# Two expert layers on one core: warm rounds, gate words, own-row word and low parts rearranged around the routing

## The edit

- `PARTS`, the parts in which the row one-hots are built and used, are 4, 8 and 12 tiles instead of three times 8.
- The own-row word of `id_words` is made by ScalarE in two halves of the tiles; TensorE waits for the half that a part needs.
- The warm rounds after the ranking products are 6 instead of 8 (8 transposes each). The round in the head of `moe` is gone.
- `gate_words` is laid out tile first and columns innermost, both where VectorE writes it and where TensorE reads it.
- In the first layer, VectorE makes the first two low parts of the weights before it waits for the placed ids, instead of after the gate words.

```diff
--- before.py
+++ after.py
@@ -463,7 +463,8 @@
     tag = f"m{m + 1}"
     TILES = lg.shape[1]
 
-    PARTS = [slice(n, n + TILES // 3) for n in range(0, TILES, TILES // 3)]
+    PARTS = [slice(0, TILES // 6), slice(TILES // 6, TILES // 2), slice(TILES // 2, TILES)]
+    HALVES = [slice(0, TILES // 2), slice(TILES // 2, TILES)]
     E = W.E
     SK = 1 - m
     COL = SK + E * m + m
@@ -478,7 +479,7 @@
         row_hot = sb("row_hot", [P, P, TILES], BF16)
         col_is = sb("col_is", [P, NCOL, TILES], BF16)
         pieces = sb("gate_pieces", [P, 3, TILES], BF16)
-        gate_words = sb("gate_words", [P, 3, NCOL, TILES], BF16)
+        gate_words = sb("gate_words", [P, TILES, 3, NCOL], BF16)
         id_words = sb("id_words", [P, 2, NCOL, TILES], BF16)
         at = sb("at", [P, 2, TILES], mybir.dt.int16)
         tile_word = sb("tile_word", [P, TILES], BF16)
@@ -611,13 +612,13 @@
             pe.wait_ge(made, 5)
             pe.matmul(ps_tot, ones[:], chosen[:].rearrange("p i e -> p e i"), start=True, stop=True)
             pe.matmul(ps_rank, neg_lower[:], chosen[:], start=True, stop=True).then_inc(ranked, 1)
-            stay_warm(pe, ident, ps_spare[:], 8)
+            stay_warm(pe, ident, ps_spare[:], 6)
 
             pe.wait_ge(words_made, 4)
             pe.matmul(ps_ids, ones[:], empty[:], start=True, stop=False)
             pe.wait_ge(tile_words, 1)
-            pe.wait_ge(own_words, 1)
             for n, part in enumerate(PARTS):
+                pe.wait_ge(own_words, 1 if part.stop <= HALVES[0].stop else 2)
                 pe.wait_ge(rows_ready, n + 1)
                 for i in range(part.start, part.stop):
                     ins = pe.matmul(ps_ids, row_hot[:, :, i], id_words[:, :, :, i], start=False, stop=(i == TILES - 1))
@@ -632,7 +633,8 @@
                     W.hi(act, 0, 0, n)
             act.wait_ge(words_made, 2)
             act.wait_ge(col_equal, 1)
-            act.mul(id_words[:, 1, :, :].rearrange("p c i -> p (c i)"), col_is[:].rearrange("p c i -> p (c i)"), own_word[:, 0:1]).then_inc(own_words, 1)
+            for half in HALVES:
+                act.mul(id_words[:, 1, :, half], col_is[:, :, half], own_word[:, 0:1]).then_inc(own_words, 1)
             if m == 0:
                 for n in range(W.N1, W.N):
                     W.hi(act, 0, 0, n)
@@ -703,6 +705,9 @@
             dve.tensor_copy(starts[:, 2 * E + 2:2 * E + 3], base[:, 0:1]).then_inc(starts_made, 1)
             dve.tensor_copy(starts[:, 0:E], base[:]).then_inc(starts_made, 1)
             dve.tensor_copy(starts[:, E:E + 2], tiles_incl[:, E - 1:E].to_broadcast([P, 2])).then_inc(starts_made, 1)
+            if m == 0:
+                for n in range(2):
+                    W.lo(dve, 0, 0, n)
             dve.wait_ge(starts_made, 5 if m == 0 else 4)
             dve.wait_ge(placed, 1)
             link(dve.tensor_reduce(ids[:], ps_ids.rearrange("p w c -> p c w"), AX.X, ALU.add))
@@ -1103,11 +1108,10 @@
 
             for n in range(4):
                 pe.transpose(ps_h[n][:, P * WHOLE:P * WHOLE + P], ident[:], ident[:])
-            stay_warm(pe, ident, ps_y[0][:, 0:P], 1)
             for n, some in enumerate(HALVES):
                 pe.wait_ge(gates_spread, n + 1)
                 for i in range(some.start, some.stop):
-                    ins = pe.matmul(ps_gates, row_hot[:, :, i], gate_words[:, :, :, i], start=(i == 0), stop=(i == TILES - 1))
+                    ins = pe.matmul(ps_gates, row_hot[:, :, i], gate_words[:, i, :, :], start=(i == 0), stop=(i == TILES - 1))
                 if n == 0:
                     turn_x(0, 0)
             ins.then_inc(gates_placed, 1)
@@ -1323,8 +1327,8 @@
 
             dve.wait_ge(gates_split, 5)
             for some in HALVES:
-                wide = [P, 3, NCOL, some.stop - some.start]
-                dve.tensor_tensor(gate_words[:, :, :, some], col_is[:, :, some].unsqueeze(1).to_broadcast(wide), pieces[:, :, some].unsqueeze(2).to_broadcast(wide), ALU.mult).then_inc(gates_spread, 1)
+                wide = [P, some.stop - some.start, 3, NCOL]
+                dve.tensor_tensor(gate_words[:, some, :, :], col_is[:, :, some].rearrange("p c i -> p i c").unsqueeze(2).to_broadcast(wide), pieces[:, :, some].rearrange("p w i -> p i w").unsqueeze(3).to_broadcast(wide), ALU.mult).then_inc(gates_spread, 1)
             dve.wait_ge(routed, 1)
             start_spans(dve)
 
@@ -1335,7 +1339,7 @@
                 dve.tensor_tensor(x_lo[:, :, w], ps_x[n % 2][:, 0:D].rearrange("p (c t) -> p c t", c=DC)[:, :, 0:w.stop - w.start], x_hi[:, :, w].bitcast(F32), ALU.subtract).then_inc(x_lo_done, 1)
 
             if m == 0:
-                for n in range(W.N1):
+                for n in range(2, W.N1):
                     W.lo(dve, 0, 0, n)
             for n in range(X):
                 x_low(0, n)
```

## The program it belongs to

```python
def _moe2_ref(x, w_gate, w1, w2) -> np.ndarray:
    logits = x @ w_gate
    expert_idx = np.argmax(logits, axis=1)
    probs = softmax(logits)             # max subtracted, 1e-9 added to the sum
    gate_w = probs[np.arange(N), expert_idx]
    for e in range(E):                  # E = 8, D = 384, F = 1024, N = 3072
        mask = expert_idx == e
        h = np.maximum(x[mask] @ w1[e], 0.0)
        out[mask] = gate_w[mask, None] * (h @ w2[e])
```

## Where the time went without the edit

| what | value |
|---|---|
| median of three runs | 577.31 us |
| the profiled execution, own time | 577.75 us |
| its span in the profile | 576.0 us |
| TensorE matmul busy | 543.3 us (94%) |
| VectorE busy | 381.3 us (66%) |
| ScalarE busy | 255.9 us (44%) |
| GpSimd busy | 255.5 us (44%) |
| `stay_warm` in the routings, transposes | 144 |
| `stay_warm` in the heads of `moe`, transposes | 16 |
| granted TensorE clock, 141.0 to 143.7 us | 1.00 |
| granted TensorE clock, 145.5 to 147.3 us | 0.75 |
| granted TensorE clock, 147.3 to 151.3 us | 0.50 |
| granted TensorE clock, 320.0 to 326.7 us | 1.00 |
| granted TensorE clock, 328.3 to 344.0 us | 0.50 |

### One profiled run, no edit

How to read it: one execution, slowest core, us unless ns; L and a number is a source line. 1 busy time by engine, 2 the same in 40 slices (tenths; PEclk the granted TensorE clock), 3 DMA queues, 4 the chain that set the end, 5 groups by cost and what they waited for, 6 DMA issues and landing times. The chain is left out here.

```text
span 576.0 us, 16027 instructions
## 1 busy us (share of the span) xinstructions
PE 543.3 (94%) x5527; PEld 512.8 (89%) x5528; DVE 381.3 (66%) x831; ACT 255.9 (44%) x712; POOL 255.5 (44%) x372
## 2 busy tenths in 40 slices
PE   5899999988899999999988889999999999999994
PEld 4789999977699999999976869999999999999994
DVE  5789888867588878888835517473847464737331
ACT  1233333333267656777742027262736362627230
POOL 6987778735334455444403323332433322324241
PEclk9999999997789999999998859999999999999998
DMA  9788888876357776774658514454444444111101
GB/s 155 142 166 177 163 162 166 166 258 224 108 177 243 250 247 202 219 240 125 177 176 319 155 39 155 152 160 150 153 158 156 161 142 156 51 42 47 41 2 40
DMA packets 114129, 89.59 MB, mean 156 GB/s; under 512 B 80672, under 2 KB 104931, under 8 KB 114080
## 3 DMA queue, kind: packets, MB, share of 16 engines
q1 hardware_dynamic: 105744, 73.96, 45.2%
q0 software_dynamic: 7776, 14.82, 9.4%
q10 hardware_dynamic: 560, 0.20, 0.2%
HBM read 80.44 MB, written 13.27 MB: 163 GB/s over the span
## 5 line engine op out<-in xcount | busy, mean ns | idle before, releaser
L769 DVE TENSOR_TENSOR w_lo<-w_raw,w_hi 128x384 fp32r<-128x384 f32 (+1 forms) x224 | 129.8, 606 | 4.2 <-ACT w_hi L764 3.7
L1123 PE MATMUL e_ps_h<-e_x_hi,w_hi 128*128 128x192 f32 (+3 forms) x384 | 121.1, 315 | 2.2 <-DVE e_x_lo L1335 2.2
L764 ACT CAST w_hi<-w_raw 128x384 fp32r<-128x384 f32 (+1 forms) x224 | 120.1, 566 | 4.3 <-issue 4.3
L1124 PE MATMUL e_ps_h<-e_x_lo,w_hi 128*128 128x192 f32 (+3 forms) x384 | 120.8, 315 | 0.0
L1125 PE MATMUL e_ps_h<-e_x_hi,w_lo 128*128 128x192 f32 (+3 forms) x384 | 120.8, 315 | 0.0
L1377 DVE SCALAR_TENSOR_TENSOR e_h_lo<-e_ps_h,e_h_hi 128x128 fp32r<-128x128 f32 (+1 forms) x192 | 70.2, 395 | 44.0 <-ACT e_h_hi L1279 35.0
L1123 PE MATMUL e_ps_y<-w_hi,e_h_hi 128*128 128x384 f32 x272 | 95.6, 351 | 0.0
L1125 PE MATMUL e_ps_y<-w_hi,e_h_lo 128*128 128x384 f32 x272 | 91.4, 336 | 0.0
L1124 PE MATMUL e_ps_y<-w_lo,e_h_hi 128*128 128x384 f32 x272 | 91.3, 336 | 0.0
L1123 PEld LDWEIGHTS e_ps_h<-e_x_hi,w_hi 128*128 128x128 f32 x384 | 74.3, 194 | 4.3 <-DVE e_x_lo L1335 2.9
L1124 PEld LDWEIGHTS e_ps_h<-e_x_lo,w_hi 128*128 128x128 f32 x384 | 74.2, 193 | 0.9
(11 more groups left out here) (205 smaller groups left out, 932.8 us busy)
## 6 DMA issues: line engine op xcount, KB each, us to landing
w_raw<-in_moe_w_dram SPq DMA_DIRECT2D x32, 1536.0 KB, 6.5
r_in<-in_r_dram SPq DMA_DIRECT2D x24, 192.0 KB, 3.2
k_in<-in_k_dram SPq DMA_DIRECT2D x24, 192.0 KB, 4.0
v_in<-in_v_dram SPq DMA_DIRECT2D x24, 192.0 KB, 4.0
x_rows<-rows SPq DMA_DIRECT2D x24, 192.0 KB, 3.4
w_raw<-x_rows SPq DMA_DIRECT2D x4, 768.0 KB, 8.8
e_late_x<-x_rows SPq DMA_DIRECT2D x2, 768.0 KB, 6.9
x_in<-x_rows,e_ent_in POOLq DMA_INDIRECT x33, 3.1
```

The costliest lines, as they stand in the source:

```text
L764: act.copy(self._of(self.hi1[par], self.hi2[par], n), self._of(self.raw1[par], self.raw2[par], n)).then_inc(self.hi_done[par], 1)
L769: eng.tensor_tensor(self._of(self.lo1[par], self.lo2[par], n), self._of(self.raw1[par], self.raw2[par], n), self._of(self.hi1[par], self.h ...
L1123: pe.matmul(o, s_hi, m_hi, start=(k == 0), stop=False)
L1124: pe.matmul(o, s_hi, m_lo, start=False, stop=False)
```

## A guess before measuring

TensorE's own order of work was taken to set the end between routing and first expert. Gains of 1.8 + 0.1 + 3.4 = 5.3 us, less 0.5 for small waits, took 577.3 to 572.5 us, between 570.0 and 575.6.

## Timing with the edit

The edit saved 0.52% of the run time.

The changed kernel takes 574.01 us (median of seven runs, 572.86 to 574.89) against 577.31 us of the kernel before in the same measurement. The ratio is 0.9948, with a 95% interval from 0.9931 to 0.9966: faster by 0.5%, within the forecast range, but by 3.3 us where 4.8 had been forecast. The profiled execution has a span of 573.2 us, before 576.0 us.

A forecast was written before the change was run, and what follows sets the result against it.

The forecast's parts named there:

- small waits: Whole kernel: 0.5 us taken off the summed gain of 5.3 us for new small waits.
- Placement in layer 2: Second layer's routing: 16 fewer warm transposes end the warming at 320.7, so placing starts 1.8 us sooner.
- Placement in layer 1: First layer's routing: smaller first part brings 0.4 us, a sooner clock fall may lose as much; 0.1 us counted.
- Heads: Both layers, before the first expert: dropped round of 1.7 us each, gathers landing before TensorE asks; 3.4 us.
- The layout for TensorE: TensorE's gate products in the heads: contiguous columns help little at the low clock; nothing counted.
- The low parts in VectorE's idle time: VectorE before the ids: two low parts fill idle time, offsetting its slower gate words; nothing on the path.
- The clock as the way to a slower end: Both layers: less warming prolongs the half clock, could cost 3 us a layer, giving 578.5 us; slower had chance 0.04.

The follow-up runs named there:

- the fastest kernel: Changed kernel with three pieces innermost, TensorE's head order changed, first gate-word half made early, a warm round before the gate products, and the register edit: 567.80 us (0.9825).

## Afterwards

### Why the forecast held, and which term of it was too large

A layer falls into its routing (up to the sum that makes the row ids), its head (from there to the first expert product) and its experts. The main cause of the measured gain, 577.31 to 574.01 us, is that TensorE does less in places where its own work set the end. In the profiles the routings and heads are together 3.26 us shorter, where the forecast had added up 5.3 us and taken off 0.5 for small waits. With 16 of 64 warm transposes gone, the placement products of the second layer start when their inputs are there: its routing takes 13.74 us instead of 15.31. The heads are 0.81 and 0.64 us shorter, each by less than the warm round that was dropped. The fewer warm rounds alone brought the kernel before from 577.5 to 574.4 us (ratio 0.9942), as much as the whole change; the smaller parts, halves and moved low parts alone brought nothing that can be measured (ratio 1.0012, 0.9989 to 1.0035).

**Placement in layer 2: 1.8 us forecast, 1.57 us measured.** The mechanism was right: the warm transposes ended after the inputs were there. The forecast took the 64 transposes at their length in one profile, 8.33 us. In four profiles of kernels with 64 of them they took 7.15 to 9.91 us with the clock, and the routing 13.89 to 16.69 us. So the gain from leaving 16 out is anything from nearly nothing to 3 us in one execution, and what the change really did was to take the warming off the path. That the forecast met the profile so nearly is in part luck. The smaller parts add 0.27 us (14.01 us with fewer rounds alone, 13.74 us with the parts as well).

**Placement in layer 1: 0.1 us forecast, 0.24 us measured.** The forecast set 0.4 us from a smaller first part against products slowed by the clock. TensorE's idle time in front of them grew to 1.70 us and its clock fell sooner, as feared; they started 0.28 us sooner. But the 24 products took 3.58 us, before 3.54: with their strided operands they didn't depend on the clock.

**Heads: 3.4 us forecast, 1.45 us measured.** This is the term that was mis-sized. It added up the two dropped rounds, 1.7 us each, and the step that failed is that both gathers land before TensorE asks for them. It took the gathers as fixed. The new layout of the gate words made VectorE step 48 bytes from one column flag to the next, and a half of them took 2.54 us, where 1.5 had been allowed for and 0.86 was the time before. They run at the same time as the two GpSimd instructions that issue the gathers, and those grew from 1.56 and 1.50 us to 3.20 and 2.02. The data landed late, and TensorE waited 1.71 us for it in layer 1 and 1.42 us in layer 2. The other half of the step failed too: the first half of the gate words was to be done when TensorE got there, and TensorE waited 0.29 and 0.91 us for it. With the rounds dropped from the kernel before and nothing else, the heads were 1.28 and 1.63 us shorter, 2.9 us in all. With the round put back into the changed kernel they took the same time as without (10.66 and 13.72 us against 10.57 and 13.71); with the old layout put back and no round they took 10.10 and 12.94 us.

The time of the first gather instruction in layer 1 followed what VectorE did beside it. It was 3.20 us beside halves of 2.54 us, 2.28 beside halves of 1.58 us, 1.56 beside halves of 0.86 us, and 1.22 us with no gate words beside it. In both layers it ended 0.9 to 1.1 us after the half of the gate words that was running when it began, as long as an undisturbed gather instruction takes (1.00 to 1.03 us). In layer 1 of the changed kernel the half ended at 150.32 us and the instruction at 151.36. These times fit an instruction that stands still until that half is through. The Trainium skill, in SBUF — State Buffer, section "Who interferes with whom", says that a VectorE instruction with two SBUF inputs contends with a GpSimd instruction that reads SBUF, and of VectorE's two-port modes that whoever issues first holds the shared ports for the whole instruction. The gate words have two SBUF inputs, and these numbers agree. The same section of the Trainium skill infers that a `tensor_tensor`, which the gate words are, doesn't stall the making of DMA descriptors on GpSimd. The times here say that it stalls the instruction that issues these gathers.

**The layout for TensorE: nothing counted, 1.3 us a half measured.** Twelve gate products went from 2.63 to 1.36 us. The forecast held that contiguous columns help little at the low clock, but the clock wasn't what made these products long. Their columns lay 48 bytes apart, and they took 2.61 us in the kernel before where the granted clock was 0.96, and 2.64 us where it was 0.50 all through (the kernel before with an edit of its loop registers). Contiguous, they take 1.36 us at 0.50. That gain is real, but with the late gathers it only lengthens a wait. It pays once VectorE's side is mended: with the three pieces innermost a half took 1.58 us, the heads fell to 9.73 and 11.42 us, and the kernel took 571.0 us.

**The low parts in VectorE's idle time: nothing on the path.** Right; two of them took 1.29 us in a wait that had been 1.66 us.

**The clock as the way to a slower end.** It had been given up to 3 us a layer. In the changed kernel the half clock (1.2 GHz) lasted 6.9 us into the first layer's experts and 5.0 us into the second's, before 4.7 and 3.2 us. An expert product at the half clock takes twice as long (one follows the other by 0.32 us against 0.17), so half of the difference is lost time: 1.1 and 0.9 us. Subtracting half of the low time from the stage of the second experts leaves 233.1 to 233.4 us in all fourteen profiles of this study, so that it explains that stage. Whether the change causes it is only partly shown. In the second layer the low time was 2.9 to 5.1 us in the four profiles with all warm rounds, and 4.4 to 6.0 us in five with fewer and the old layout or that of the change; with the pieces innermost and fewer rounds it was 3.4, 4.8 and 0 us. In the first layer it was 3.4 to 6.2 against 3.7 to 6.9 us, which tells nothing apart.

**What was in the measured gain and not in the change.** The kernel before had a wait of 1.7 us in the logits that the profiled execution of the kernel after lacked. The same wait, 1.4 to 1.7 us at the same line, was absent in all four kernels that were built for tests from the kernel before, and there in six of the eight profiles of those built from the changed kernel, whatever they changed. It goes with a late packet of an instruction queue: 16 KB that began 2.8 to 3.3 us after the first transpose in front of the logits in the seven profiles with the wait, and 0.15 to 0.46 us after it in the seven without. In two profiles of the changed kernel with a small edit of its loop registers, meant to be neutral, the wait was there both times, and the kernel took 575.4 and 576.3 us instead of 574.0, with ratios to the kernel before of 0.9959 and 0.9971. The kernel before with that edit, without the wait, took 577.9 us (0.9998). So one part of the 0.5%, up to 1.7 us, may belong to how the program happens to run there, and with the edit on both sides the change is worth 0.3 to 0.4%. In the profiles of before and after, the wait that is gone (1.7 us) and the longer half clock (2.0 us) nearly cancel. What makes the packet late stays open.

### What to carry to other kernels

A layout that makes one engine's reads contiguous has another engine writing or reading across it: price both, and then ask what runs beside the one that got slower, since here its cost came through the gathers that it delayed. If the inner dimension is chosen so that each far-away element is used several times in a row (three pieces innermost), both engines can be served. And filler work for the clock belongs where a wait is certain to be longer: in front of work that is ready it sets the time, and by an amount that changes with the clock itself.

### What the runs showed of the hardware

VectorE's product of two bf16 operands took 0.60 us per 1,000 elements a partition with all of them in runs of twelve (1.64 us for 2,736), 1.85 with one input stepping 48 bytes at each element (5.05 us), and 1.12 with the same input read three times before each step (3.07 us). The Trainium skill, in SBUF — State Buffer, section "Specifications (TRN2)", says that full bandwidth needs two hits in each 16-byte line and that each change of line costs. That agrees in kind: the price fell when each flag was used three times.

TensorE's products with 114 moving columns 48 bytes apart took 0.22 us each, at 1.2 GHz (2.64 us for twelve) as at a granted clock of 0.96 (2.61 us). With contiguous columns they followed the clock: 0.11 us each at 1.2 GHz (1.36 us for twelve) and 0.09 us at 2.4 GHz (1.03 us, in the fastest kernel); with 135 columns 1.57 us for twelve at 1.2 GHz and 0.99 us at 2.4 GHz. The placement products, 76 columns with such steps, took 0.15 us each whether the granted clock in their stretch was 1.00 or 0.50 (3.58 us for 24 at either).

In layer 1 the time at which TensorE may start its first expert product seems to have a limit beside its inputs: with everything else sooner, 1.3 to 2.2 us of waiting remained for which the profile shows no releaser (2.6 us in the changed kernel with the edit of its loop registers). That wait took the whole gain of two experiments there: TensorE's changed order, and the first half of the gate words made early.
